# Scores of a head pair from the two row halves of TensorE, with mask and negated maximum in one VectorE instruction per head

### What does this kernel compute?

```python
# B, H, S, D = 4, 8, 768, 64; n_sink, window = 4, 128
scores = scale * np.matmul(q, k.transpose(0, 1, 3, 2))      # scale = 1/sqrt(D)
rel = pos[:, None] - pos[None, :]
keep = (pos[None, :] < n_sink) | ((rel >= 0) & (rel < window))
scores = np.where(keep, scores, -1000000000.0)
scores = scores - np.max(scores, axis=-1, keepdims=True)
a = np.exp(scores)
a = a / (np.sum(a, axis=-1, keepdims=True) + 1e-09)
return np.matmul(a, v).astype(np.float32)
# then: top-1 expert of 8, relu(x @ w1) @ w2, twice (3072 rows, 512 wide, 1024 hidden)
```

### What does the change do?

The operands of a pair are laid on the two halves of the rows: head 2k on 0 to 63, head 2k+1 on 64 to 127, each dimension once. Three 64-row products per head replace the mask product and the two 128-row products. The mask is added on VectorE by an instruction that reads scores and mask, multiplies the sum by minus the scale, writes it back to PSUM and reduces it to the negated maximum; the exponential then has scale -1. Queries are rounded and split once a block, and `qk` is half as large.

```diff
-    put("masks", np.where(keep, 0.0, NEG))
+    put("masks", np.where(keep, 0.0, NEG / SCALE))
...
-    raw = sb("raw", [P, 2, H * (P + BAND)], F32)
-    q_parts = sb("q_parts", [P, 2, H, P], F32R)
-    k_hi = sb("k_hi", [P, H, 2, BAND], F32R)
-    k_lo = sb("k_lo", [P, H, 2, BAND], F32R)
+    raw = sb("raw", [P, 2, PAIRS * (P + BAND)], F32)
+    q_hi = sb("q_hi", [P, 2, PAIRS, P], F32R)
+    q_lo = sb("q_lo", [P, 2, PAIRS, P], F32R)
+    k_hi = sb("k_hi", [P, PAIRS, 2, BAND], F32R)
+    k_lo = sb("k_lo", [P, PAIRS, 2, BAND], F32R)
...
-    masks = sb("masks", [P, 4, KEYS], BF16)
-    identb = sb("identb", [P, P], BF16)
+    masks = cst("masks").rearrange("p (a n) -> p a n", a=4)
...
+            if k == 0:
+                pe.wait_ge(q_split, b * QSTEPS + 2 * (g + 1))
+            if k % 2 == 0:
                 pe.wait_ge(k_split, b * QSTEPS + (s // 2 + 1))
...
-                pe.matmul(out, identb[:, :], masks[:, i if i < 2 else 2 + i % 2, lo:], start=True, stop=False,
-                          skip_group_check=True)
-                pe.matmul(out, q_parts[:, g % 2, h, :], hi, start=False, stop=False,
-                          skip_group_check=True)
-                mm = pe.matmul(out, q_parts[:, g % 2, h, :], lower, start=False, stop=True,
-                               skip_group_check=True)
+            for n, (queries, band) in enumerate(((q_hi, k_hi), (q_hi, k_lo), (q_lo, k_hi))):
+                for hh in range(2):
+                    rows = slice(hh * DH, (hh + 1) * DH)
+                    mm = pe.matmul(out[hh], queries[rows, g % 2, k, :],
+                                   band[rows, k, :, :].rearrange("p c n -> p (c n)")[:, keys],
+                                   start=(n == 0), stop=(n == 2), skip_group_check=True)
...
+        def round_q(g, b):
+            act.wait_ge(raw_loaded[g % 2], b * (NBLK // 2 * 16) + (g // 2 + 1) * 16)
+            nc.scalar.copy(q_hi[:, g % 2, :, :], raw_q(g)).then_inc(q_rounded, 1)
+
+        def round_k(j, b):
+            keys, keys_hi, _ = keys_of(j)
             nc.scalar.copy(keys_hi, keys).then_inc(k_rounded, 1)
...
-                                         bias=nmax[:, s % 2, hh:hh + 1],
+                                         bias=nmax[:, s % 2, hh:hh + 1], scale=-1.0,
...
-            dve.wait_ge(q_rounded, b * QSTEPS + (j // 2 + 1))
-            nc.vector.scalar_tensor_tensor(out=q_hi[lower], in0=q[lower], scalar=SCALE, in1=q_hi[lower].bitcast(F32),
-                                           op0=ALU.mult, op1=ALU.subtract).then_inc(q_split, 1)
+            dve.wait_ge(q_rounded, b * NBLK + (g + 1))
+            nc.vector.tensor_tensor(q_lo[:, g % 2, :, :], raw_q(g), q_hi[:, g % 2, :, :].bitcast(F32), ALU.subtract)\
+              .then_inc(q_split, 2)
...
-            nc.vector.tensor_reduce(nmax[:, s % 2, :], s_ps[s % 2][:, :, lo:KEYS], AX.X, ALU.max, negate=True)\
-              .then_inc(max_ready, 1)
+            dve.sem_inc(dve_steps, 1)
+            for hh in range(2):
+                scored = s_ps[s % 2][:, hh, lo:KEYS]
+                last = nc.vector.tensor_tensor_reduce(scored, scored, masks[:, i if i < 2 else 2 + i % 2, lo:], -SCALE,
+                                                      LARGE, ALU.add, ALU.min, nmax[:, s % 2, hh:hh + 1])
+            last.then_inc(max_ready, 1)
...
-            if s % 2 == 0 and has(b, s + 2):
-                split_q(s + 2, b)
+            if s % 4 == 2 and has(b, s + 2):
+                split_q((s + 2) // 4, b)
...
-        nc.vector.tensor_copy(identb[:, :], ident)
-        nc.vector.tensor_copy(masks[:, :, :].rearrange("p a n -> p (a n)"), cst("masks")).then_inc(setup, 1)
```

More of the change, by code:

```diff
@@ L50 @@
 SCALE = DH ** -0.5
+LARGE = 3.0e38
 TMAX = 32
@@ L222, in key_block, with raw_q, keys_of @@
         return i if (c == 1) == (i % 2 == 1 or i == 0) else i - 1
-    def quad_parts(j):
+    def raw_q(g):
+        return raw[:, g % 2, 0:PAIRS * P].rearrange("p (k n) -> p k n", k=PAIRS)
+    def keys_of(j):
         i, k, g = of(j)
[L227 to L231, removed]
+        pairs = slice(k, k + 2)
+        return (raw[:, g % 2, PAIRS * P:].rearrange("p (k n) -> p k n", k=PAIRS)[:, pairs, :],
+                k_hi[:, pairs, g % 2, :], k_lo[:, pairs, g % 2, :])
     def pair_copy(copy, j):
@@ L288, in scores @@
             i, k, g = of(s)
-            if s % 2 == 0:
-                pe.wait_ge(q_split, b * QSTEPS + (s // 2 + 1))
+            if k == 0:
+                pe.wait_ge(q_split, b * QSTEPS + 2 * (g + 1))
+            if k % 2 == 0:
                 pe.wait_ge(k_split, b * QSTEPS + (s // 2 + 1))
@@ L294, in scores @@
             lo = P if i == 0 else 0
[L295 to L299, removed]
-                pe.matmul(out, identb[:, :], masks[:, i if i < 2 else 2 + i % 2, lo:], start=True, stop=False,
-                          skip_group_check=True)
-                pe.matmul(out, q_parts[:, g % 2, h, :], hi, start=False, stop=False,
-                          skip_group_check=True)
-                mm = pe.matmul(out, q_parts[:, g % 2, h, :], lower, start=False, stop=True,
-                               skip_group_check=True)
+            out = [s_ps[s % 2][:, hh, lo:KEYS] for hh in range(2)]
+            keys = slice(0, BAND) if i == 0 else slice(NSINK, 2 * BAND)
+            for n, (queries, band) in enumerate(((q_hi, k_hi), (q_hi, k_lo), (q_lo, k_hi))):
[4 more added lines that the diff above has]
+                                   start=(n == 0), stop=(n == 2), skip_group_check=True)
             mm.then_inc(scores_ready, 1)
@@ L379, in rank @@
             if isinstance(b, int) and b == 0 and g == 0:
-                pe.wait_ge(setup, 2)
+                pe.wait_ge(setup, 1)
             pe.wait_ge(onehot_ready, b * NBLK + (g + 1))
@@ L394, in _ @@
                       skip_group_check=True)
-        pe.wait_ge(setup, 1)
+        pe.wait_ge(dram["const_loaded"][0], 16)
         def step(s, b):
@@ L456, in step @@
                 exps(s, b)
+            if s % 4 == 1 and has(b, s + 3):
+                round_q((s + 3) // 4, b)
             if s % 2 == 1 and has(b, s + 3):
-                round_quad(s + 3, b)
+                round_k(s + 3, b)
             if isinstance(b, int) and b == 0 and s == 2:
@@ L484, in step @@
                 stream.split_hi(nc, act, 0, 0, piece)
+        round_q(0, 0)
         for j in range(0, PAIRS, 2):
-            round_quad(j, 0)
+            round_k(j, 0)
         walk(act, step)
+    dve_steps = sem("dve_steps")
     @block.vector
@@ L515, in prepare_gate, with split_q @@
             dve.wait_ge(dve_own, 4)
-        def split_q(j, b):
-            (q, q_hi), _, _ = quad_parts(j)
-            lower = slice(DH, P)
-            dve.wait_ge(q_rounded, b * QSTEPS + (j // 2 + 1))
-            nc.vector.scalar_tensor_tensor(out=q_hi[lower], in0=q[lower], scalar=SCALE, in1=q_hi[lower].bitcast(F32),
-                                           op0=ALU.mult, op1=ALU.subtract).then_inc(q_split, 1)
+        def split_q(g, b):
+            dve.wait_ge(q_rounded, b * NBLK + (g + 1))
+            nc.vector.tensor_tensor(q_lo[:, g % 2, :, :], raw_q(g), q_hi[:, g % 2, :, :].bitcast(F32), ALU.subtract)\
+              .then_inc(q_split, 2)
         def highest(s, b):
@@ L633, in split_k @@
         def split_k(j, b):
-            _, (keys, keys_hi), keys_lo = quad_parts(j)
+            keys, keys_hi, keys_lo = keys_of(j)
             pool.wait_ge(k_rounded, b * QSTEPS + (j // 2 + 1))
@@ L1394, in turned @@
     def turned(a):
-        return a.reshape(B, H, NBLK, P, DH).transpose(0, 2, 4, 1, 3)
-    sinks = np.broadcast_to(k[:, :, :NSINK].transpose(0, 3, 1, 2)[:, None], (B, NBLK, DH, H, NSINK))
-    qk = np.concatenate([turned(q).reshape(B, NBLK, DH, H * P),
-                         np.concatenate([sinks, turned(k)], 4).reshape(B, NBLK, DH, H * BAND)], 3)
+        return a.reshape(B, PAIRS, 2, NBLK, P, DH).transpose(0, 3, 2, 5, 1, 4)
+    sinks = np.broadcast_to(k[:, :, :NSINK].reshape(B, PAIRS, 2, NSINK, DH).transpose(0, 2, 4, 1, 3)[:, None],
+                            (B, NBLK, 2, DH, PAIRS, NSINK))
+    qk = np.concatenate([turned(q).reshape(B, NBLK, P, PAIRS * P),
+                         np.concatenate([sinks, turned(k)], 5).reshape(B, NBLK, P, PAIRS * BAND)], 3)
     arrays = {
-        "qk": np.concatenate([qk, qk], 2),
+        "qk": qk,
         "v": v.reshape(B, H, NBLK, P, DH).transpose(0, 2, 3, 1, 4).reshape(B, NBLK, P, D),
```

### What did one profiled run look like?

The page is one execution under the profiler, slowest core; times in us unless marked ns, Lnnn a source line. Parts: engine busy times, 40 slices in busy tenths (PEclk is TensorE's granted clock), DMA queues, the critical chain, the costliest instruction groups (busy, mean ns, idle before and its releaser), DMA issues. The chain is left out here.

```text
span 1083.0 us, 23382 instructions
## 1 busy us (share of the span) xinstructions
PE 1002.0 (93%) x5772; PEld 841.7 (78%) x5773; DVE 507.4 (47%) x1487; ACT 494.3 (46%) x1164; POOL 255.5 (24%) x311
## 2 busy tenths in 40 slices
PE   6998989988579999999999999949999999999996
PEld 4887879888458888888888888737888888888884
DVE  4777787777636543456362662554211133111132
ACT  5776777776515532435253552505322243222242
POOL 3232333333631111131111111111111122111121
PEclk7998999999779999999999999979999999999998
DMA  5433443446057231145141551027411124111110
GB/s 194 159 130 132 157 163 137 147 153 224 21 182 280 97 135 40 53 173 187 38 168 62 186 180 40 30 74 274 144 48 41 39 82 160 39 47 41 39 39 2
DMA packets 45122, 122.87 MB, mean 113 GB/s; under 512 B 6060, under 2 KB 6940, under 8 KB 42016
## 3 DMA queue, kind: packets, MB, share of 16 engines
q1 hardware_dynamic: 36064, 99.44, 26.4%
q0 software_dynamic: 8880, 22.43, 5.7%
q10 hardware_dynamic: 144, 0.60, 0.2%
HBM read 98.86 MB, written 25.46 MB: 115 GB/s over the span
## 5 line engine op out<-in xcount | busy, mean ns | idle before, releaser
L893 PE MATMUL h_ps<-slots,xhi 128*128 (+1 forms) x440 | 181.1, 412 | 5.2 <-DVE xlo L1045 4.8
L893 PE MATMUL y_ps<-slots,hThi 128*128 x440 | 181.3, 412 | 3.9 <-DVE hTlo L1101 3.9
L895 PE MATMUL y_ps<-slots,hTlo 128*128 x440 | 174.9, 397 | 0.0
L894 PE MATMUL y_ps<-slots,hThi 128*128 x440 | 174.6, 397 | 0.0
L894 PE MATMUL h_ps<-slots,xhi 128*128 (+1 forms) x440 | 173.7, 395 | 0.0
L895 PE MATMUL h_ps<-slots,xlo 128*128 (+1 forms) x440 | 173.3, 394 | 0.0
L1101 DVE TENSOR_TENSOR hTlo<-hT_ps,hThi 128x512 fp32r<-128x512 f32 x110 | 70.8, 686 | 180.7 <-ACT hThi L1024 180.7
L993 ACT ACTIVATE hid<-h_ps 128x512 f32<-128x512 f32 x110 | 65.8, 598 | 191.8 <-PE h_ps L895 191.8
L1045 DVE TENSOR_TENSOR xlo<-x_ps,xhi 128x512 fp32r<-128x512 f32 x57 | 39.3, 690 | 239.5 <-ACT xhi L999 238.2
L1019 ACT ACTIVATE yrow<-y_ps,paybuf 128x512 f32<-128x512 f32 x55 | 37.8, 688 | 217.2 <-PE y_ps L895 217.1
L347 PE MATMUL attn_out<-values,probsT 128*128 128x64 f32 x704 | 97.9, 282 | 17.8 <-DVE xrow L559 13.2
(11 more groups left out here) (176 smaller groups left out, 1614.1 us busy)
## 6 DMA issues: line engine op xcount, KB each, us to landing
staging<-in_w SPq DMA_DIRECT2D x48, 1024.0 KB, 6.4
raw<-in_qk SPq DMA_DIRECT2D x24, 1040.0 KB, 4.9
xin<-bucket SPq DMA_DIRECT2D x57, 256.0 KB, 2.7
values<-in_v SPq DMA_DIRECT2D x24, 256.0 KB, 5.0
bucket<-zeros POOLq DMA_DIRECT2D x10, 264.0 KB, 2.4
bucket<-zeros SPq DMA_DIRECT2D x6, 264.0 KB, 2.2
paybuf<-bucket POOLq DMA_DIRECT2D x55, 8.0 KB, 2.0
consts<-in_consts ACTq DMA_DIRECT2D x1, 584.0 KB, 6.7
```

Of the source, the lines that this page charges most:

```text
L893: pe.matmul(out, lhs_hi[:, c, :], hi, start=(start and k == 0), stop=False, skip_group_check=True)
L894: pe.matmul(out, lhs_hi[:, c, :], lo, start=False, stop=False, skip_group_check=True)
L895: mm = pe.matmul(out, lhs_lo[:, c, :], hi, start=False, stop=(stop and k == len(chunks) - 1), skip_group_check=True)
```

### What were the times without the change?

| what | value |
|---|---|
| device time, median of 3 | 1083.24 us |
| profiled execution's own time; its span | 1084.55 us; 1083.0 us |
| PE, DVE, ACT, POOL busy | 1002.0, 507.4, 494.3, 255.5 us |
| attention's instructions on PE | about 11 to 300 us |
| first score product | starts at 10.94 us; PE idle 3.95 us before it, until VectorE's copy of the masks |
| from 100 to 250 us | 14 of the 24 blocks, so 10.7 us a block; PE busy 139.3, DVE 114.1, ACT 109.6 us |
| load of raw (queries and keys) | 1040 KB a block, 4.9 us from issue to landing; DMA engines 0.41 busy from 100 to 250 us |
| granted clock, 100 to 250 us | 0.99 to 1.00 |

### What was expected?

TensorE was taken to set the attention's pace. Side by side: 1083 - 12 + 4 - 2 = 1073 us; loads in a row: 1083 + 4 - 2 = 1085; weighed by chance 1077, range 1066 to 1091.

### What happened to the run time?

Slower: a run takes 2.7% more time than it did.

The changed kernel takes 1114.69 us (median of 4 runs, 1108.24 to 1128.74) where the kernel before takes 1083.42 (1082.9 to 1085.0): ratio 1.0267, 95% interval 1.0233 to 1.0302. It is slower, and its runs spread more: from the shortest to the longest the mean granted clock goes down from 0.928 to 0.905. Times here are medians of all runs, while a ratio leaves out the slow runs, those over 1.5% above the kernel's fastest (here the one of 1128.74). The profiled execution took 1108.88 us, span 1107.1.

The account below looks back on a forecast made before the run.

Parts of the forecast that it names:

- If the two halves load and multiply side by side, this halves.: Attention scores: a pair's six products occupy TensorE 0.71 us, 2.84 a block; halving saves at most 1.4 us a block.
- gain of 0.5 us a block: Attention: the part of the side-by-side saving expected to arrive, 12 us over 24 blocks; two of four steps gain nothing.
- six loads in a row: Pair's scores: six float32 weight loads following one another at 0.12 us take 0.72 us; TensorE gains nothing, 1085 us.
- TensorE sets the pace.: Attention, 100 to 250 us: a block takes 10.7 us, with TensorE idle only about 0.6 before the weighing.
- a shorter score phase turns into a wait there: Step shown: the weighing begins 0.12 us after VectorE's copy ends, so a shorter score phase becomes waiting.
- VectorE: +4 us.: VectorE's maximum in the chain to the normalised rows grows by 0.16 us a block, 4 us in all.
- Start: -2 us.: Kernel start: no mask copy and half the query and key bytes, saving 2 us.
- The way to the slower side: Loads in a row plus accumulator cost of 0.1 us per head, 0.2 a step: about 1090 us; slower overall 0.26.

Follow-up runs that it names:

- padded queries: Changed kernel with each head's queries zero-padded in the other head's rows, products over 128 rows; with rounding spread and GpSimd's split earlier, 1116.58 us, ratio 1.0313.

### Why was the prediction wrong?

**The main cause.** The prediction gave 1077 us with a range of 1066 to 1091, and 1114.69 was measured. The step that failed is one the sum didn't have: it took TensorE's clock as full throughout. The six products of a pair now cover 64 rows each, and in or just behind the first block of a batch, where there are 132 keys and not 260, the granted clock falls from 2.4 to 1.2 GHz and stays there for 17, 55 and 10 us. The kernel before has one such fall, of 7 us. A block takes 10.8 us at 2.4 GHz and 17.9 at 1.2; from 150 to 200 us the mean granted clock was 0.51 and TensorE ran 250 products where the kernel before ran 390. With the same instructions over all 128 rows (scores not per head) the clock stayed full and the kernel took 1076.75 us, 38 us less. In the profiled executions the missing term is 32.2 us between the first and the last block's normalisation, 286.4 against 254.2. With some extra full-row products in the first two blocks of each batch, which do nothing else, the changed kernel took 1084.58 us: 30 us less for more work.

**Rows or idle time.** The Trainium skill, TensorE: Matmul & The Clock Gate, Part 1, says that the gate sets the clock by how busy the array has been. Read as idle time alone, that doesn't explain the trace. The falls at 83.2 and 151.4 us stand at a wait of 0.7 us for the normalised rows, the third, at 240.2 us, in none. The kernel before waits 1.2 us once in each of the last three batches and keeps its full clock through two of these three waits. First the changed kernel, then the one before:

```profile
83.08 1.03 PE L348 MATMUL attn_out<-values,probsT 128*128 128x64 f32 x4 [0.67 <-DVE xrow L565]
```

```profile
158.93 0.66 PE L347 MATMUL attn_out<-values,probsT 128*128 128x64 f32 x4 [1.22 <-DVE probsT L238]
```

And from 160 to 200 us the changed kernel's TensorE is busy 10.00 of every 10 us by its records while the clock stays at 1.2 GHz. With two full-row products a head and the mask on VectorE, TensorE is idle more (busy 8.8 of 10 us at the full clock, against 9.1), and yet the clock is back within 7 to 10 us. What these runs show is that half-row products cost the clock. How much of it the empty rows do, and how much the 0.4 us of idle time in 10 that half rows add against full ones, no run separates.

**"If the two halves load and multiply side by side, this halves."** They do run side by side: two heads' loads share 0.11 us, where one full-row load takes as long. The phase didn't halve: from its first load to the weighing it went from 0.71 to 0.56 us, and half-row loads wait 0.17 us behind full-row work. The full-row load after them starts 0.33 us after the last half-row one instead of 0.11. From the gate's loads to the weighing the changed kernel takes 1.55 us and the kernel before 1.52, so 0.03 us more. The prediction's gain of 0.5 us a block, 12 us in all, measured 0 at the full clock: 10.8 us a block in both. Its other case, six loads in a row at 0.12 us each, is what full rows show: there the stretch is 1.61 us. The Trainium skill, TensorE: Matmul & The Clock Gate, Part 3, gives a packed group one product's time plus about 4 ns for each further tile. The trace agrees inside the group, where a pair takes the 0.11 us of one load; the 0.17 us before the group and the further 0.2 behind it come on top here.

**"TensorE sets the pace."** True of part of the block. Once a block VectorE's chain to the normalised rows ends last: TensorE's wait for it is 2.3 us over three blocks after and was 1.4 before (107.5 to 140 us). The prediction said that a shorter score phase turns into a wait there, and that held. Taking the mask product off TensorE in the kernel before, with two full-row products a head, shortened the gate-to-weighing stretch to 1.36 us, and the blocks still became 11.0 us long: TensorE's waits grew from 1.4 to 3.6 us over the three blocks, probably because VectorE had two splits and the longer maxima.

**VectorE: +4 us.** The size was about right. The two masked instructions take 453 ns each, plus an accumulator read of 142 that mostly overlaps, 0.88 us a pair; 0.86 was forecast. With full rows, one plain reduction in their place shortened a block by 0.1 us, 2.4 us over 24.

**Start: -2 us.** The first normalisation came at 26.3 us instead of 29.1, so 2.8 us (27.0, so 2.1, with full rows). Right.

**What was left out on the other side.** The first block of a batch is shorter in the new layout: 9.1 to 9.2 us against 10.8 of the kernel before, at the full clock. The kernel before waits 1.2 us there for VectorE's copy of the turned probabilities, the changed one 0.2. Three such blocks give 4.8 us and the start 2.1. The one fall of the clock in the kernel before costs it 2.9 us more (a block of 13.7 us instead of 10.8). The full-row version loses part of that in the last blocks and beats the kernel before by 6.6 us. The prediction had no term for these blocks.

**The way to the slower side.** It was named as weight loads in a row and a costlier accumulator, 1090 us. The loads weren't in a row, and the accumulator added 0.02 us a pair to the forecast. The time ended slower by another way, the clock, that neither the sum nor the rivals had, and lay 24 us beyond the range. That the chance of slower was put at 0.26 doesn't count for it, since that chance stood for the other way.

**What stays open.** Whether the empty rows alone take the clock, or only together with the waits. Why the mask on VectorE alone, with full rows, also loses the clock for a block per batch (1096.0 us): fewer products or more waits. And why a kernel near the edge differs so from run to run: with the mask on TensorE and half rows, ten runs lay between 1083.45 and 1115.17 us.

### What carries over to other kernels?

Before removing work from a TensorE that is near its full clock, look at the stretch with the smallest products: if less of the array works there, the clock may fall, and the blocks after it take up to 17.9 us instead of 10.8. Half-row products in pairs have a price at the way in and out: with three products a head it ate the gain, and longer groups weren't tried. To see whether rows or waits cost the clock, run the same instructions over all rows, or add full-row products that do nothing else, and read the granted clock by windows and the idle time beside it.

### What was unexpected in the hardware?

- Half-row products cost the clock where the same products over all rows kept it, and once low it stayed low for 55 us (151 to 206 us) with TensorE 10.00 of 10 us busy by its records from 160 us on.
- The order of issue didn't matter for row halves: with three products of one head ahead of the other's, both heads' first loads still stand together at 108.64 us, and a block took 10.8 us.
- Full-row and half-row work don't follow each other smoothly: 0.17 us in, about 0.2 us more than the usual 0.11 out.
- With padded queries, an eight-column VectorE instruction took 1.24 us instead of 0.23 beside a GpSimd tensor_tensor of 64x512 of 1.26 us, and an eight-column product of two SBUF tensors took 0.70 instead of 0.16 where it ran beside that split. The Trainium skill, SBUF — State Buffer, Who interferes with whom, has a lock for this: the port pair that VectorE and GpSimd share is held for a whole instruction. The trace agrees: at 117.37 us VectorE's 1.24 us end with GpSimd's 1.26, which began at 117.32.
